# Leaky activation without the mix matrix: slope by ScalarE, maximum in the bank, splits moved to GpSimd

### What does this kernel compute?

```python
kv_flat = mean_4x4(kv) @ w_sr                      # 768 keys = values
a = softmax(q @ kv_flat.T / sqrt(128))
x = a @ kv_flat
h = x @ w_in1;  g = maximum(h, 0) + alpha * minimum(h, 0);  x = g @ w_out1
h = x @ w_in2;  g = h * sigmoid(1.702 * h);                 out = g @ w_out2
```

### What was edited?

The first MLP no longer uses mix. With s = min(alpha, 1/max(alpha, 1)), max(h, s*h) gives the leaky activation up to a factor of the row of w_out1 and, for alpha over 1, a sign of the column of w_in1; both are folded into the weights in the prologue. Each chunk now takes a scaled copy by ScalarE, a maximum in the PSUM bank by VectorE, a cast by ScalarE and a subtraction by VectorE. In the second MLP the gelu stays in its bank and ScalarE makes every high part. GpSimd makes the high and low parts of the exponentials and of the queries. The three first up-projections of the second MLP run their high passes first in every tile, and the scores stand at chunks 2 to 7.

```diff
-    EXP_AT = {7: 0, 9: 1, 10: 2, 12: 3, 13: 4, 15: 5}
-    ATTEND_AT = {11: 0, 13: 1, 14: 2}
-    SCORES_AT = {2: 0, 4: 1, 5: 2, 7: 3, 8: 4, 10: 5}
-    SUMS_AT = (5, 6, 7)
-    MAX_AT = (11, 12, 13)
+    EXP_AT = {4: 0, 6: 1, 8: 2, 10: 3, 12: 4, 13: 5}
+    ATTEND_AT = {9: 0, 11: 1, 13: 2}
+    OUT_AT = 5
+    SCORES_AT = {2: 0, 3: 1, 4: 2, 5: 3, 6: 4, 7: 5}
+    SUMS_AT = (11, 12, 13)
+    MAX_AT = (8, 9, 10)
+    KEEP_WARM = 6
...
 GpSimd
+            def sign_columns(i):
+                nc.gpsimd.tensor_tensor(w_raw[0][:, piece(i)], w_raw[0][:, piece(i)], sign_row[:, piece(i)],
+                                        ALU.mult).then_inc(up0_signed, 1)
+            def queries_hi(b):
+                pool.wait_ge(q_in, b * DMA + DMA)
+                pool.wait_ge(scores_done, b * KC)
+                nc.gpsimd.tensor_tensor(q_hi[:], q_raw[:], f32(ones[:, 0:1]).broadcast_to([P, TOK]),
+                                        ALU.mult).then_inc(q_hi_made, 1)
+            def weights_hi(b, c):
+                pool.wait_ge(exp_done, b * KC + (KC + c + 1))
+                if c >= A_RING:
+                    pool.wait_ge(attended, b * KC + (KC + c - A_RING + 1))
+                nc.gpsimd.tensor_tensor(a_hi[:, c % A_RING, :], s_sb[:, c, :],
+                                        f32(ones[:, 0:1]).broadcast_to([P, TOK]), ALU.mult).then_inc(pool_hi_made, 1)
+            def split_and_sum(b):
+                weights_lo(b, 0)
+                if not isinstance(b, int):
+                    queries_hi(b + 1)
+                    queries_lo(b + 2)
                 for c in range(1, KC):
+                    weights_lo(b, c)
+                for c in range(1, KC):
+                    add_exponentials(b, c)
...
 ScalarE
-            def relu_hi(t, f):
+            def bend(t, f):
                 act.wait_ge(up_done, t * UPS + (f + 1))
-                nc.scalar.activation(g_hi[:, f % RING, :], ps_h[:, f % RING, :], ACT.Relu).then_inc(act_done, 1)
+                nc.scalar.activation(bent[:, f % RING, :], ps_h[:, f % RING, :], ACT.Copy,
+                                     scale=slope[:, f:f + 1]).then_inc(bent_made, 1)
+            def leaky_hi(t, f):
+                act.wait_ge(leaky_done, t * CH + (f + 1))
+                nc.scalar.copy(g_hi[:, f % RING, :], ps_h[:, f % RING, :]).then_inc(act_done, 1)
             def gelu(t, f):
                 act.wait_ge(up_done, t * UPS + (CH + f + 1))
-                nc.scalar.activation(gelu_home(t)[:, f % RING, :], ps_h[:, f % RING, :],
+                nc.scalar.activation(ps_h[:, f % RING, :], ps_h[:, f % RING, :],
                                      ACT.Gelu_apprx_sigmoid).then_inc(act_done, 1)
-                if f in CAST_ON_ACT:
-                    act.wait_ge(act_done, t * UPS + (CH + f + 1))
-                    nc.scalar.copy(g_hi[:, f % RING, :], gelu_home(t)[:, f % RING, :]).then_inc(act_cast, 1)
+            def gelu_hi(t, f):
+                act.wait_ge(act_done, t * UPS + (CH + f + 1))
+                nc.scalar.copy(g_hi[:, f % RING, :], ps_h[:, f % RING, :]).then_inc(act_cast, 1)
...
                 for f in range(CH):
                     gelu(t, f)
                     if score and f in SCORES_AT:
                         scores_to_sbuf(t + 1, SCORES_AT[f])
                     if attend and f == ATTENDED_AT:
                         attended_hi(t + 1)
+                    gelu_hi(t, f)
...
 VectorE
+            def leaky(t, f):
+                dve.wait_ge(bent_made, t * CH + (f + 1))
+                nc.vector.tensor_tensor(ps_h[:, f % RING, :], ps_h[:, f % RING, :], bent[:, f % RING, :],
+                                        ALU.max).then_inc(leaky_done, 1)
+            def leaky_lo(t, f):
                 dve.wait_ge(act_done, t * UPS + (f + 1))
-                nc.vector.scalar_tensor_tensor(g_lo[:, f % RING, :], ps_h[:, f % RING, :], 0.0,
-                                               f32(g_hi[:, f % RING, :]), ALU.max, ALU.subtract).then_inc(g_split, 1)
+                nc.vector.tensor_tensor(g_lo[:, f % RING, :], ps_h[:, f % RING, :], f32(g_hi[:, f % RING, :]),
+                                        ALU.subtract).then_inc(g_split, 1)
...
 TensorE
-                if first(t):
-                    pe.wait_ge(mix_split, 1)
-                passes(ps_y1[:], mix_hi[:], mix_lo[:], x_hi[:], x_lo[:], False, False)
                 for f in range(CH - LAG, CH):
                     down(t, 0, f)
...
-                if first(t) or last(t):
-                    for f in range(LAG):
-                        up_by_hi(t, 1, f)
-                    for f in range(LAG):
-                        up_by_lo(t, 1, f)
+                for f in range(LAG):
+                    up_by_hi(t, 1, f)
+                for f in range(LAG):
+                    up_by_lo(t, 1, f)
                 for f in range(CH):
-                    if f >= LAG or not (first(t) or last(t)):
+                    if f >= LAG:
                         up(t, 1, f)
                     if score and f in SCORES_AT:
                         scores(t + 1, SCORES_AT[f])
```

More of the change, by code:

```diff
@@ L31, in attention_mlp_kernel @@
     w_in1: bass.AP,
-    w_in1T: bass.AP,
     w_out1: bass.AP,
     alpha: bass.AP,
+    alpha_rows: bass.AP,
     w_in2: bass.AP,
@@ L137, in attention_mlp_kernel @@
         alpha_sb = sb("alpha_sb", [P, CH])
-        one_less = sb("one_less", [P, CH])
+        slope = sb("slope", [P, CH])
+        down_by = sb("down_by", [P, CH])
+        alpha_top = sb("alpha_top", [P, CH])
+        alpha_inv = sb("alpha_inv", [P, CH])
+        turned = sb("turned", [P, CH])
+        alpha_by_rows = sb("alpha_by_rows", [CH, P])
+        signs = sb("signs", [CH, P])
         col_max = sb("col_max", [P, BLOCKS])
@@ L191, in attention_mlp_kernel @@
         alpha_made = sem("alpha_made")
-        down0_scaled = sem("down0_scaled")
-        down0_begun = sem("down0_begun")
+        rows_in = sem("rows_in")
+        slope_made = sem("slope_made")
+        sign_steps = sem("sign_steps")
+        sign_made = sem("sign_made")
+        sign_stored = sem("sign_stored")
+        up0_signed = sem("up0_signed")
         down0_weighed = sem("down0_weighed")
@@ L234, in attention_mlp_kernel @@
         act_done = sem("act_done")
+        bent_made = sem("bent_made")
+        leaky_done = sem("leaky_done")
+        pool_hi_made = sem("pool_hi_made")
         act_cast = sem("act_cast")
-        dve_cast = sem("dve_cast")
         g_split = sem("g_split")
@@ L268, in attention_mlp_kernel @@
         STEPS = 2 + (GROUPS - 1) + 1
[L270 to L276, removed]
+        sums0_ps = ps_y2[0:SQ, :]
         block = ctx.enter_context(nc.Block())
@@ L322, in _ @@
             sp.dma_start(w_raw[1][:], w_out1).then_inc(w_in[1], DMA)
-            sp.dma_start(w_in1T_sb, w_in1T).then_inc(w_in[2], DMA)
+            sp.wait_ge(sign_stored, DMA)
+            row = sign_rows.rearrange("c j -> (c j)").rearrange("(o n) -> o n", o=1)
+            sp.dma_start(sign_row[:], row.broadcast_to([P, FF])).then_inc(w_in[2], DMA)
             sp.dma_start(w_raw[0][:], w_in1).then_inc(w_in[0], DMA)
@@ L333, in _ @@
                 load_queries(t + 3)
+                spread_max(t + 1)
                 spread_inverse(t + 1)
-                spread_max(t + 1)
                 store(t)
+            spread_max(TILES - 2)
             spread_inverse(TILES - 2)
-            spread_max(TILES - 2)
             store(TILES - 3)
@@ L390, in subtract_max, with weights_lo, add_exponentials @@
                         diff_done, 1)
-            def sum_exponentials(b):
-                for c in range(1, KC):
[L395 to L402, removed]
+            def weights_hi(b, c):
[4 more added lines that the diff above has]
+                                        f32(ones[:, 0:1]).broadcast_to([P, TOK]), ALU.mult).then_inc(pool_hi_made, 1)
+            def weights_lo(b, c):
+                if first(b):
+                    pool.wait_ge(a_hi_made, KC + c + 1)
+                else:
+                    weights_hi(b, c)
+                    pool.wait_ge(pool_hi_made, b * KC + (c + 1 - KC))
+                nc.gpsimd.tensor_tensor(a_lo[:, c % A_RING, :], s_sb[:, c, :], f32(a_hi[:, c % A_RING, :]),
+                                        ALU.subtract).then_inc(a_split, 1)
+            def add_exponentials(b, c):
+                pool.wait_ge(exp_done, b * KC + (KC + c + 1))
+                if c > 1:
+                    pool.wait_ge(exp_sum_done, b * (KC - 1) + (c - 1))
+                elif not first(b):
+                    pool.wait_ge(sum_steps, b * STEPS + 1)
+                nc.gpsimd.tensor_tensor(exp_sum[:], (s_sb[:, 0, :] if c == 1 else exp_sum[:]), s_sb[:, c, :],
+                                        ALU.add).then_inc(exp_sum_done, 1)
+            def split_and_sum(b):
[3 more added lines that the diff above has]
+                    queries_lo(b + 2)
+                for c in range(1, KC):
+                    weights_lo(b, c)
```

(146 more changed lines are left out.)

89 lines of the change are left out of this document (29 added, 60 removed).

### What did one profiled run look like?

The page is one execution under the profiler, slowest core; times in us unless marked ns, Lnnn a source line. Parts: engine busy times, 40 slices in busy tenths (PEclk is TensorE's granted clock), DMA queues, the critical chain, the costliest instruction groups (busy, mean ns, idle before and its releaser), DMA issues.

```text
span 1291.6 us, 19643 instructions
## 1 busy us (share of the span) xinstructions
PE 1281.4 (99%) x5642; PEld 1053.9 (82%) x5642; DVE 976.1 (76%) x1733; ACT 909.1 (70%) x1579; POOL 414.5 (32%) x322
## 2 busy tenths in 40 slices
PE   8999999999999999999999999999999999999998
PEld 6788888888888888888888888888888888888886
DVE  7797776877868778777687786876877868778765
ACT  4967676777677776777677777777677767777665
POOL 5924315134052250431513405225043151340400
PEclk8999999999999999999999999999999999999999
DMA  9000100000000000010000000000000000000000
GB/s 381 25 22 17 33 8 24 24 8 33 8 24 24 16 24 19 14 33 8 24 24 8 33 8 24 24 16 24 22 10 33 8 24 24 8 24 9 16 17 9
DMA packets 17935, 36.81 MB, mean 28 GB/s; under 512 B 3456, under 2 KB 3584, under 8 KB 17280
## 3 DMA queue, kind: packets, MB, share of 16 engines
q1 hardware_dynamic: 17632, 36.54, 8.1%
q10 hardware_dynamic: 288, 0.07, 0.0%
HBM read 30.22 MB, written 6.39 MB: 28 GB/s over the span
## 4 chain that ended last, share of the span: by engine, by line
PE 98%; DMA 1%; issue 0%; DVE 0%; ACT 0%; POOL 0%; SPq 0%; ACTq 0%; POOLq 0%
PE ps_y L859 14%; PE ps_y L863 14%; PE ps_y L860 14%; PE ps_h L859 14%; PE ps_h L863 14%; PE ps_h L860 14%; PE ps_x L863 3%; PE ps_x L859 3%; PE ps_x L860 3%; PE ps_s L859 2%; PE ps_s L863 2%; PE ps_s L860 2%; DMA kv_raw<-kvT 1%; PE ps_y L920 0%; DVE pooled L821 0%
## 5 line engine op out<-in xcount | busy, mean ns | idle before, releaser
L758 DVE SCALAR_TENSOR_TENSOR g_lo<-ps_h,g_hi 128x512 fp32r<-128x512 f32 x384 | 262.6, 689 | 193.5 <-ACT g_hi L543 188.4
L389 POOL TENSOR_TENSOR s_sb<-s_sb,max_sb 128x512 f32<-128x512 f32 x138 | 179.1, 1335 | 676.4 <-DMA max_sb<-max_row 676.4
L547 ACT ACTIVATE g_full<-ps_h 128x512 f32<-128x512 f32 x368 | 220.1, 599 | 180.1 <-PE ps_h L863 169.9
L543 ACT ACTIVATE g_hi<-ps_h 128x512 fp32r<-128x512 f32 x384 | 226.3, 596 | 145.6 <-PE ps_h L863 145.0
L859 PE MATMUL ps_y<-g_hi,down_hi 128*128 128x512 f32 x768 | 299.0, 389 | 0.1
L863 PE MATMUL ps_y<-g_lo,down_hi 128*128 128x512 f32 x768 | 299.1, 389 | 0.0
L860 PE MATMUL ps_y<-g_hi,down_lo 128*128 128x512 f32 x768 | 298.8, 389 | 0.0
L768 DVE TENSOR_TENSOR g_lo<-g_full,g_hi 128x512 fp32r<-128x512 f32 x368 | 252.1, 690 | 42.0 <-ACT g_hi L551 35.6
L401 POOL TENSOR_TENSOR exp_sum<-exp_sum,s_sb 128x512 f32<-128x512 f32 x92 | 140.5, 1527 | 89.8 <-ACT s_sb L516 89.1
L863 PEld LDWEIGHTS ps_y<-g_lo,down_hi 128*128 128x128 f32 x768 | 144.1, 188 | 30.7 <-DVE g_lo L768 0.6
L859 PEld LDWEIGHTS ps_y<-g_hi,down_hi 128*128 128x128 f32 x768 | 144.2, 188 | 30.4 <-issue 0.5
(11 more groups left out here) (175 smaller groups left out, 1744.5 us busy)
## 6 DMA issues: line engine op xcount, KB each, us to landing
kv_raw<-kvT SPq DMA_DIRECT2D x12, 512.0 KB, 7.0
inv_sb<-inv_row SPq DMA_DIRECT2D x24, 256.0 KB, 3.0
outT<-out_sb SPq DMA_DIRECT2D x24, 256.0 KB, 2.0
q_raw<-qT SPq DMA_DIRECT2D x23, 256.0 KB, 2.7
max_sb<-max_row SPq DMA_DIRECT2D x23, 256.0 KB, 3.0
w_raw<-w_out SPq DMA_DIRECT2D x1, 1024.0 KB, 8.5
g_full<-w_in1T SPq DMA_DIRECT2D x1, 1024.0 KB, 10.5
w_raw<-w_in SPq DMA_DIRECT2D x1, 1024.0 KB, 12.5
```

The lines of the kernel that those rows point to most:

```text
L389: nc.gpsimd.tensor_tensor(s_sb[:, c, :], s_sb[:, c, :], max_sb[:], ALU.subtract).then_inc(diff_done, 1)
L543: nc.scalar.activation(g_hi[:, f % RING, :], ps_h[:, f % RING, :], ACT.Relu).then_inc(act_done, 1)
L547: nc.scalar.activation(gelu_home(t)[:, f % RING, :], ps_h[:, f % RING, :], ACT.Gelu_apprx_sigmoid).then_inc(act_done, 1)
L758: nc.vector.scalar_tensor_tensor(g_lo[:, f % RING, :], ps_h[:, f % RING, :], 0.0, f32(g_hi[:, f % RING, :]), ALU.max, ALU.subtract).then_i ...
```

### How long did it take before?

| | |
|---|---|
| time of the profiled execution | 1293.42 us |
| its span | 1291.6 us |
| PE busy | 1281.4 us (99%), 5642 matmuls |
| DVE busy | 976.1 us (76%) |
| ACT busy | 909.1 us (70%) |
| POOL busy | 414.5 us (32%) |
| granted TensorE clock | 0.997 |
| the chain that ended last | PE 98%, DMA 1% |

### Faster or slower?

New time over old: 1.0489, so slower.

The changed kernel takes 1357.61 us (median of 4 runs, 1357.55 to 1358.06) against 1294.4 us of the kernel before in the same comparison: ratio 1.0489, 95% interval 1.0471 to 1.0507. It is 63.2 us slower. In the profiled executions the span grows from 1291.6 to 1355.9 us, by 64.3 us, at the same granted clock of 0.997.

A forecast was written before the change was run, and what follows sets the result against it. The prediction took TensorE to bound the kernel, busy 99% of the span. Its terms: 1294.35 - 16.3 (removed passes) + 39.6 (score stall) = 1317.6, say 1317 us, range 1300 to 1329.

The forecast's parts named there:

- main term: Start of the second MLP: TensorE stalls 1.8 us before the second score block, 39.6 us over 22 scoring tiles.
- the removed passes: Every tile on TensorE: three mix passes fewer, 0.68 us per tile, 16.3 us saved over 24 tiles.
- engine load alone would allow it: ScalarE's scale plus cast cost about 1.0 us of a 1.36 us chunk; GpSimd's list of about 34 us fits a tile.
- zero, give or take 3 us: Prologue and tile 0: fewer mix matmuls against added filler passes and GpSimd work, net zero within 3 us.
- The way to the other side: Second score block: ScalarE early or TensorE late enough that the stall vanishes, leaving 1278 us; faster was given 0.14.

### Why was the prediction wrong?

The prediction was slower by 23 us, 1317 us with a range to 1329; measured were 1357.61 us, 63 us slower. Its direction and its main term held, and two terms were missing. In the trace the difference adds up as: the score copy 39.6 us, the first MLP of tiles 1 to 22 31.7, that of tile 0 7.7, less 16.3 for the removed passes. The last tiles add 1.9 us: 1.1 in the last tile's first MLP, gone with the activation in two steps, and 0.8 in the stage before it, which has no scores. These rounded terms add up to 64.6 us, the spans differ by 64.3.

**The main cause of the measured outcome: what stands ahead of the score copy, 39.6 us.** The prediction said that the second score block of a tile would wait 1.8 us for the copy of the first, because the copy stands behind gelu, cast, gelu, cast, gelu on ScalarE while TensorE, with the low passes of its first three up-projections bunched and the block a chunk earlier, needs only 2.04 us to get there. In the tile looked at the second block came 1.74 us late, TensorE's weight loads show this wait in 22 tiles, and the stage from the first up-projection of y to that of the next x went from 23.88 to 25.69 us: 39.6 us in all, the same as forecast. That this is ScalarE's order and not its total load was shown from both sides. With the copy put ahead of the two waiting casts, and no work taken away, the changed kernel took 1339.9 us, 17.7 us less; 0.97 us per tile stayed, with three gelus still ahead of the copy. And with the dense scores and bunched up-projections alone in the kernel before, whose ScalarE is only 69% busy, the time was 1323.05 us instead of 1294: 29 of the 39.6 us. The remaining 0.49 us per tile fits the one cast more that the changed kernel has ahead of the copy, which was not run alone.

**The removed passes, 16.3 us, were sized right.** Where nothing waits in the first MLP, its stage is 0.68 us shorter: with the activation made in two steps (a relu and a subtraction) and no mix passes it took 27.88 us instead of 28.56, and 24 times 0.68 is 16.3.

**The step that failed: "engine load alone would allow it", for the first MLP.** The prediction compared rates, about 1.0 us of ScalarE for a 1.36 us chunk, and gave this stage no wait. But each operand of the down-projection now passes four operations on two engines in turn: scaled copy 0.7, maximum 0.7, cast 0.6, subtraction 0.7 us, 2.7 us before signalling, where relu and a subtraction took 1.3 us. A rate below the chunk's keeps the pipeline going; it does not shorten its latency at the two places where TensorE's lead over its operands is cut. Behind the last up-projection only down-projections of 0.68 us each follow, and TensorE lost 0.66 us there. Behind the 1.3 us table load for the exponential, with exponentials and the output copy packed close after it, the casts were late, and 0.78 us went. That share was shown by taking the load away: with exponentials in place of gelu, so that no table is loaded in a tile, the kernel took 1340.41 us. Together 1.44 us in each of 22 tiles, 31.7 us, twice what the removed passes give; with two steps in place of four the kernel took 1323.39 us, and the first MLP's stage had no wait left.

The Trainium skill, page "ScalarE: Activation LUTs", section "What ACT_TABLE_LOAD costs", puts a switch of tables at 1283 ns of load plus about 1380 ns of drain. The trace agrees with the load (1.28 us) and not with the drain: the load started 0.01 us after the cast in front of it ended (599.12 to 599.13), and the next scaled copy started 1.41 us after the load did.

**The other step that failed: prologue and tile 0 "zero, give or take 3 us".** The prologue came out as zero (39.98 and 39.85 us to the first up-projection). But tile 0's first MLP took 33.84 us instead of 26.88. Beyond 0.227 us a pass, TensorE lost 8.0 us there, at a granted clock of 1.00. The distances between its starts divide them: 1.1 us before the pass that needed a low part of the exponentials from GpSimd, 4.7 us before passes that needed a high or low part of the first activation, and most of the rest in the passes right behind those waits. So in the changed kernel tile 0 lost above all to the four-step chain. Taking the chain away did not give all of it back: with two steps the stage took 31.03 us, because TensorE then came earlier to GpSimd's part and waited 3.0 us for it, and eight passes behind it started 0.42 to 0.43 us after the one before, at a granted clock of 0.54 (61.01 to 64.76 us), the lower level of 1.2 GHz.

**The way to the other side did not come.** The prediction's rival, a score wait that vanishes and 1278 us, needed ScalarE at the copy 1.8 us earlier. ScalarE had been idle for 3.46 us before the first gelu, and the gelus wait for TensorE's own passes, so a lighter ScalarE would not have brought the first gelu forward. With the copy ahead of the two casts it came 1.26 us earlier, and TensorE still lost 0.97 us per tile. Nor would 1278 us have followed from that wait alone: in the one tile without scores, the bunched up-projections made TensorE wait for the first down-projection's operand, and that stage grew from 19.72 to 20.48 us (to 20.31 with the two scheduling edits alone in the kernel before).

### What carries over to other kernels?

Check two things besides the load of each engine: the latency from producer to consumer at every place where the lead shrinks (the last chunks, behind a table load, at a stage change), and what stands in an engine's program order ahead of the operation that frees a single buffer. Denser placing of blocks that share one PSUM bank costs as soon as the distance between them is less than the list of operations ahead of the copy. When a wait is filled with work taken from behind it, look at what that work had been hiding: with three attention passes moved into the first MLP's last wait, 0.6 us per tile went there and 0.55 us came back at the next.

### What did the runs show of the hardware that was not expected?

VectorE's subtraction that makes the low part of y (the first MLP's output), both operands in SBUF, took 693 ns (median of 24) in the kernel before, where in the tile looked at GpSimd had finished its sums by then, and 1583 ns in the changed kernel, where GpSimd was adding exponentials. The operation in front of it, with one operand in PSUM and in the same overlap, took 0.68 us. The Trainium skill, page "Advanced Engine Details and Errata", section "GPSIMD Details", says that GpSimd shares a read and a write interface with VectorE and conflicts with instructions that have two SBUF inputs; the trace agrees. In the changed kernel this was hidden. With three attention passes moved ahead, in between the last down-projections of the first MLP, it became the new wait: that stage fell by 0.6 us per tile, the next one rose by 0.55 us, and the kernel took 1356.23 us.

ScalarE's scaled copy, its scale read per partition, took 709 ns on average against 604 ns for the plain cast of the same bank (the cast also writes another type). The Trainium skill, page "ScalarE: Activation LUTs", section "What ACT_TABLE_LOAD costs", puts such an operand at about 93 ns; the 105 ns here agree roughly.

A wait cost TensorE more than its length: after the wait for the score copy, its next pass started 0.34 us behind (628.83 to 629.17) where 0.23 us is usual. It was 0.33 or 0.34 us at 21 such waits of the changed kernel.
